# Recurrence and two expert layers on one core: merged visits, reordered VectorE work, and another order of the first phase

**Profile.** The page is one execution under the profiler, slowest core; times in us unless marked ns, Lnnn a source line. Parts: engine busy times, 40 slices in busy tenths (PEclk is TensorE's granted clock), DMA queues, the critical chain, the costliest instruction groups (busy, mean ns, idle before and its releaser), DMA issues.

```text
span 1000.1 us, 24303 instructions
## 1 busy us (share of the span) xinstructions
PE 975.8 (98%) x10230; PEld 788.7 (79%) x10230; DVE 605.6 (61%) x1479; ACT 406.0 (41%) x700; POOL 39.6 (4%) x54
## 2 busy tenths in 40 slices
PE   5989999999999999999999999999999999999998
PEld 5778788777777877787778888888888888888887
DVE  6879878888778777869645774433434334334332
ACT  4647534343434434433444553333333333333332
POOL 5710000000000000000000000000000000000000
PEclk8789999999999999999999999999999999999999
DMA  6521331012101300110003411001010010000000
GB/s 216 192 86 46 94 111 55 18 34 83 53 18 34 102 34 26 34 44 32 3 12 125 161 63 65 0 1 64 1 64 1 1 64 1 23 9 1 33 1 32
DMA packets 28844, 50.75 MB, mean 51 GB/s; under 512 B 2368, under 2 KB 17728, under 8 KB 28736
## 3 DMA queue, kind: packets, MB, share of 16 engines
q1 hardware_dynamic: 28736, 49.19, 15.1%
HBM read 39.75 MB, written 9.44 MB: 49 GB/s over the span
## 4 chain that ended last, share of the span: by engine, by line
PE 79%; DVE 10%; ACT 6%; issue 5%; DMA 1%; SPq 0%; DVEq 0%; ACTq 0%
PE psum L1253 34%; PE psum L1227 32%; PE psum L997 3%; ACT u_sb L749 2%; DVE act_g L1536 2%; DVE act_g L1541 2%; PE psum L1121 1%; PE psum L1129 1%; ACT g_hi L836 1%; PE psum L965 1%; DVE tmp L1396 1%; PE psum L1116 1%; DVE x_inv L1400 1%; PE psum L1082 1%; DVE gram_or_states L1476 1%
## 5 line engine op out<-in xcount | busy, mean ns | idle before, releaser
L1227 PE MATMUL psum<-x_hi,w 128*128 128x512 f32 x1152 | 394.3, 395 | 0.0
L1253 PE MATMUL psum<-g_hi,w 128*128 128x512 f32 x1152 | 391.5, 395 | 0.0
L1253 PEld LDWEIGHTS psum<-g_hi,w 128*128 128x128 f32 x1152 | 216.1, 188 | 50.0 <-issue 2.0
L1547 DVE TENSOR_TENSOR g_lo<-act_g,g_hi 128x512 fp32r<-128x512 f32 x192 | 132.5, 690 | 201.4 <-ACT g_hi L836 201.3
L1227 PEld LDWEIGHTS psum<-x_hi,w 128*128 128x128 f32 x1152 | 216.1, 188 | 48.4 <-issue 0.2
L1253 PE MATMUL psum<-g_lo,w 128*128 128x512 f32 x576 | 224.6, 390 | 0.0
L1227 PE MATMUL psum<-x_lo,w 128*128 128x512 f32 x576 | 224.5, 390 | 0.0
L836 ACT ACTIVATE g_hi<-act_g 128x512 fp32r<-128x512 f32 x192 | 121.3, 632 | 244.9 <-PE psum L1253 194.2
L823 ACT ACTIVATE act_g<-act_g,half 128x512 f32<-128x512 f32 x87 | 63.0, 724 | 187.2 <-DVE act_g L1536 187.2
L1541 DVE TENSOR_TENSOR act_g<-act_g 128x512 f32<-128x512 f32 x96 | 66.4, 691 | 112.6 <-ACT act_g L829 112.6
L1253 PEld LDWEIGHTS psum<-g_lo,w 128*128 128x128 f32 x576 | 108.2, 188 | 21.0
(11 more groups left out here) (128 smaller groups left out, 633.9 us busy)
## 6 DMA issues: line engine op xcount, KB each, us to landing
kt_sb<-in_k_t SPq DMA_DIRECT2D x24, 256.0 KB, 4.4
qt_sb<-in_q_t SPq DMA_DIRECT2D x24, 256.0 KB, 3.5
ring<-in_v_s SPq DMA_DIRECT2D x24, 192.0 KB, 2.8
between_layers<-y_out SPq DMA_DIRECT2D x6, 768.0 KB, 3.9
x_sb<-between_layers SPq DMA_DIRECT2D x6, 768.0 KB, 5.6
result<-y_out SPq DMA_DIRECT2D x5, 768.0 KB, 3.9
gram_or_states<-in_k_s SPq DMA_DIRECT2D x15, 192.0 KB, 2.5
wi_st<-in_w_in SPq DMA_DIRECT2D x7, 384.0 KB, 3.7
```

The source lines that it names most:

```text
L1227: ins = pe.matmul(h_ps[n % 2][:, :], w_in_part(layer, f // GW, part)[:, kt, fs], x[:, kt, :], start=(kt == 0 and j == 0), stop=(kt == KT - ...
L1253: ins = pe.matmul(acc[kt][:, :], w_out_part(layer, f // GW, part)[:, f % GW, ds], g[n % 2][:, :], start=(f == 0 and j == 0), stop=(f == NF ...
L1547: dve.tensor_tensor(g_lo[n % 2][:, :], act_g[n % 2][:, :], g_hi[n % 2][:, :].bitcast(F32), ALU.subtract).then_inc(g_lo_ready, 1)
```

**Timings so far.**

| what | value |
|---|---|
| time, median of 3 runs | 1000.73 us (998.84 to 1001.04) |
| the profiled execution: its own time, its span | 1001.78 us, 1000.1 us |
| mean granted TensorE clock | 0.988 |
| TensorE busy | 975.8 us (98%) |
| VectorE busy | 605.6 us (61%) |
| ScalarE busy | 406.0 us (41%) |
| VectorE busy in 105 to 560 us of the span | 348.59 of 455.00 us |
| TensorE busy, granted clock, 50 to 54 us | 1.79 of 4.00 us, 0.92 |
| TensorE busy, granted clock, 54 to 58 us | 3.05 of 4.00 us, 0.50 |
| TensorE busy, granted clock, 58 to 62 us | 4.00 of 4.00 us, 0.72 |
| nine matmuls of a first product in tile 2, from 239.43 us | 2.04 us |

**Reference program.**

```python
def _attn_ref(q, k, v, beta):                  # batch 4, heads 8, seq 768, head_dim 48
    k_n = k / (np.linalg.norm(k, axis=-1, keepdims=True) + 1e-06)
    state = np.zeros((B, H, D, D))
    for t in range(S):
        y[:, :, t] = np.einsum('bhd,bhde->bhe', q[:, :, t], state)
        v_old = np.einsum('bhde,bhd->bhe', state, k_n[:, :, t])
        state = state + beta[:, :, t] * np.einsum('bhd,bhe->bhde', k_n[:, :, t], v[:, :, t] - v_old)
    return y

def _moe_ref(x, w_in, w_out):                  # 3072 tokens, 384 -> 2048 -> 384
    h = x @ w_in
    g = np.where(h >= 1, h, np.where(h <= -1, 0.0, (h + 1) ** 2 / 4.0))
    return g @ w_out

def _moe2_ref(x, w_in, w_out):                 # the same sizes
    r = np.maximum(x @ w_in, 0.0)
    return (r * r) @ w_out

y = _attn_ref(q, k, v, beta)                   # then (batch, time) rows of 8 * 48 features
result = _moe2_ref(_moe_ref(y, ...), ...)
```

**Change tried.**

- Tiles 1 to 4: the keys by queries of items 0, 1 and 2 move from steps 2, 4 and 5 to steps 5, 7 and 9, where they follow `substitute` on TensorE, and their masks follow the residual on VectorE. The two halves of `change_by_rows` stand together behind the second product; before, the second half stood in the next first product.
- VectorE scales the next block's values behind a residual and not ahead of it. The next chunk's inverse starts a step later in these tiles, and its diagonals are taken in the second half of their step.
- ScalarE copies one of a solve's four results ahead of g_hi and three behind it in these tiles; before, all four stood ahead.
- Tile 0: residuals, solves and products stand one step later, the first outputs too.
- Ahead of the loop: three items of keys by queries stand ahead of the diagonal blocks of chunk 1 on TensorE; there are fewer and other filler matmuls; VectorE does chunk 1's norm work behind the last copy of u, and half of the low parts of x behind the start of chunk 1's inverse.
- One item's queries get a buffer of their own; the key rows get three buffers in place of four.

The diff, cut to its core:

```diff
         kn_loaded = [sem(f"kn_loaded{i}") for i in range(2)]
         kn_first_loaded = [sem(f"kn_first_loaded{i}") for i in range(2)]
         v_loaded = [sem(f"v_loaded{i}") for i in range(RING)]
@@ -282,7 +300,7 @@
         y_done = sem("y_done")
         state_ready = sem("state_ready")
         other_zero = sem("other_zero")
-        ks_loaded = [sem(f"ks_loaded{i}") for i in range(RING)]
+        ks_loaded = [sem(f"ks_loaded{i}") for i in range(KEY_ROWS)]
         u_rows_ready = sem("u_rows_ready")
         change_done = sem("change_done")
...
         running_ready = sem("running_ready")
@@ -313,7 +331,8 @@
         SHORT_PIECES = (0, 5, 8, 11, 14, 17, 20, 23, 27, BLK - 1)
         EARLY = 3
         BY_POOL = EARLY + 1
-        SHORT = 14
+        SHORT = 10
+        FILLED = (22, 23, 24, 25, 26, 28, 30)
         AHEAD = 3
         FIRST_PIECES = (AHEAD, 5, 7, 9, 11, 12, 14, 15, 17, 18, 20, 21, 23, 25, 26, 28, 29, BLK - 1)
         CROWDED = 9
@@ -353,31 +372,31 @@
             return u_sb[0:rows, head // 2, at:at + D]
 
         def solve_at(t, f):
+
+            if t + 1 >= NC:
+                return None
+            if t == 0:
+                return NB + f - 10 if 10 <= f < 10 + NB else None
+            return NB * (t + 1) + (f - 6) // 2 if f in (6, 8, 10, 12) else None
+
+        def residual_at(t, f):
 
             if t + 1 >= NC:
                 return None
             if t == 0:
                 return NB + f - 9 if 9 <= f < 9 + NB else None
-            return NB * (t + 1) + (f - 6) // 2 if f in (6, 8, 10, 12) else None
-
-        def residual_at(t, f):
-
-            if t + 1 >= NC:
-                return None
-            if t == 0:
-                return NB + f - 8 if 8 <= f < 8 + NB else None
             return NB * (t + 1) + (f - 5) // 2 if f in (5, 7, 9, 11) else None
 
         def scaled_at(t, f):
 
-            k = solve_at(t, f)
+            k = residual_at(t, f)
             if k is not None:
                 return k + 1 if k % NB < NB - 1 else None
-            return NB * (t + 1) if t + 1 < NC and f == (7 if t == 0 else 4) else None
+            return NB * (t + 1) if t + 1 < NC and f == (8 if t == 0 else 4) else None
 
         def products_at(t, f):
 
-            at = {9: 0, 10: 1, 11: 2, 14: 3} if t == 0 else {2: 0, 4: 1, 5: 2, 14: 3}
+            at = {10: 0, 11: 1, 12: 2, 13: 3} if t == 0 else {5: 0, 7: 1, 9: 2, 14: 3}
             return B * (t + 1) + at[f] if t + 1 < NC and f in at else None
 
         def blocks_of(n):
@@ -395,7 +414,7 @@
 
         def outputs_at(t, f):
 
-            at = {13: 0, 15: 2}
+            at = {13 if t else 14: 0, 15: 2}
             return B * (t + 1) + at[f] if t + 1 < NC and f in at else None
 
         def change_at(t, f):
@@ -412,8 +431,8 @@
 
         def inverse_at(t, f):
 
-            n, at = (t + 2, f - 7) if t and f >= 7 else (t + 1, f + 9)
-            if t == 0 or t == 1 and f < 7:
+            n, at = (t + 2, f - 8) if t and f >= 8 else (t + 1, f + 8)
+            if t == 0 or t == 1 and f < 8:
                 n, at = 2, t * NF + f - 9
             return (n, at) if n < NC and 0 <= at <= 14 else (None, None)
 
...
@@ -483,11 +506,12 @@
                 sp.dma_start(kn_sb[:, m % 2, :, :], k_n[m // B][:, heads(m % B), :]).then_inc(kn_loaded[m % 2], 16)
 
             def load_ks(k):
-                if k < (BY_BLOCK + 1) * NB:
-                    sp.wait_ge(first_s_done, HALVES * (NB - 1))
+                nth = changes_to(*divmod(k, NB))
+                if nth < KEY_ROWS:
+                    sp.wait_ge(y_done, BY_BLOCK * B)
                 else:
-                    sp.wait_ge(change_done, 2 * B * (changes_to(*divmod(k, NB)) - RING + 1))
-                sp.dma_start(ks_sb[k % RING].rearrange("p h e -> p (h e)"), k_s[k]).then_inc(ks_loaded[k % RING], 16)
+                    sp.wait_ge(change_done, 2 * B * (nth - KEY_ROWS + 1))
+                sp.dma_start(ks_sb[nth % KEY_ROWS].rearrange("p h e -> p (h e)"), k_s[k]).then_inc(ks_loaded[nth % KEY_ROWS], 16)
 
             def load_v(k):
                 if k < 2 * NB:
...
@@ -855,15 +883,20 @@
                 if changed_at(t, f) is not None:
                     solved_rows(changed_at(t, f))
                 k = solve_at(t, f)
-                if k is not None:
+                if k is not None and not t:
                     for b in range(B):
                         solved(k, b)
+                if k is not None and t:
+                    solved(k, 0)
                 if f == NF - 1 and t + 1 < NTT:
                     beside(t, f)
                     x_high(0, t + 1)
                     g_high(n)
                 else:
                     g_high(n)
+                    if k is not None and t:
+                        for b in range(1, B):
+                            solved(k, b)
                     beside(t, f)
                 if t == 0 and change_at(t, f) in (0, 2):
                     first_states(change_at(t, f))
@@ -887,14 +920,17 @@
             for m in range(B):
                 gram_out(m)
             split_weights(0, 0, 0)
+            kq_out(0)
             split_weights(0, 0, 1)
+            kq_out(1)
             split_weights(0, 1, 0)
+            kq_out(2)
             gd_out(1, 0)
+            kq_out(3)
+            split_weights(0, 1, 1)
+            gram_out(B)
             gd_out(1, 1)
-            split_weights(0, 1, 1)
-            for m in range(B):
-                kq_out(m)
-            for m in range(B, 2 * B):
+            for m in range(B + 1, 2 * B):
                 gram_out(m)
             split_weights(0, 2, 0)
             split_weights(0, 2, 1)
...
@@ -1141,18 +1172,17 @@
 
                 n, i = divmod(k, NB)
                 pe.wait_ge(u_rows_ready, changes_to(n, i) + 1)
-                pe.wait_ge(ks_loaded[k % RING], 16 * (n - BY_BLOCK + 1))
-                if i:
-                    pe.wait_ge(running_ready, 2 * changes_to(n, i))
-                else:
-                    pe.wait_ge(kq_ready, 2 * (B * n + B - 1))
+                at_turn, slot = divmod(changes_to(n, i), KEY_ROWS)
+                pe.wait_ge(ks_loaded[slot], 16 * (at_turn + 1))
+                wait(pe, running_ready, 2 * changes_to(n, i))
+                pe.wait_ge(kq_ready, 2 * (B * n + min(i + 1, B - 1)))
                 wait(pe, change_done, 2 * B * changes_to(n, i) + B * turn)
                 for a in range(HP):
                     for hp in range(2):
                         for b in (turn, turn + 2):
                             rows = block_rows(b)
                             at = (turn * HP + a) * D
-                            ins = pe.matmul(change_ps(b)[hp * DP:hp * DP + D, at:at + D], ks_sb[k % RING][rows, 2 * a + hp, :],
+                            ins = pe.matmul(change_ps(b)[hp * DP:hp * DP + D, at:at + D], ks_sb[slot][rows, 2 * a + hp, :],
                                             u_rows[rows, 2 * a + hp, :], start=True, stop=True)
                             if a == HP - 1:
                                 ins.then_inc(change_done, 1)
...
@@ -1226,8 +1256,6 @@
                     for j, (part, x) in enumerate(((HIGH, x_high), (HIGH, x_low), (LOW, x_high))):
                         ins = pe.matmul(h_ps[n % 2][:, :], w_in_part(layer, f // GW, part)[:, kt, fs], x[:, kt, :],
                                         start=(kt == 0 and j == 0), stop=(kt == KT - 1 and j == 2))
-                    if kt == 0 and n < STEPS and f and changed_at(t, f - 1) is not None:
-                        change_by_rows(changed_at(t, f - 1), 1)
                 ins.then_inc(h_done, 1)
 
             def second_product(n):
@@ -1261,22 +1289,24 @@
                 first_grams_of(b)
             for m in range(B):
                 gram_of(m)
-            for hp in range(2):
-                diagonals_of(1, hp)
-            for m in range(B):
+            for m in range(B - 1):
                 keys_by_queries(m)
-            for m in range(B, 2 * B):
+            diagonals_of(1, 0)
+            keys_by_queries(B - 1)
+            gram_of(B)
+            diagonals_of(1, 1)
+            for m in range(B + 1, 2 * B):
                 gram_of(m)
             pe.wait_ge(mask_ready, 2)
             pe.wait_ge(eye_ready, 2)
+            pe.wait_ge(gd_ready, 2)
             for _ in range(SHORT):
                 pe.matmul(spare_ps[0:BLK, 0:BLK], eye[:, 0:BLK], later[:, 0:BLK], start=True, stop=True)
-            for j in range(27, BLK - 1, 2):
+            for j in FILLED:
                 pe.wait_ge(inv_chain, inv_count(j))
                 keep_busy(3 * P, spare_ps)
             pe.wait_ge(inv_chain, CH)
             keep_busy(4 * P, spare_ps)
-            keep_busy(3 * P, spare_ps)
             for part in range(HALVES):
                 first_solve(0, part)
             for k in range(1, NB):
@@ -1305,8 +1335,11 @@
                     second_product(n - 1)
                 if residual_at(t, f) is not None:
                     substitute(residual_at(t, f))
```

(110 more changed lines are left out.)

**Predicted.** TensorE was taken to bound the first layer; savings of 4.5 + 4 + 2 + 0.5 = 11 us from 1000.7 gave 989.7, forecast as 990 us. Expected range 982 to 997 us, with a chance of 0.9 for faster by over 0.2%.

**Outcome.** New time over old: 1.0192, so slower.

The changed kernel takes 1019.41 us (median of 4 runs, 1017.94 to 1021.68) against 1000.88 us before. The ratio of the means is 1.0192, with a 95% interval from 1.0168 to 1.0215: it is slower, by some 18.5 us.

A forecast was written before the change was run, and what follows sets the result against it.

The forecast's parts named there:

- keeps a crowded VectorE: Tiles 1 to 4: said of VectorE in each tile, beside the 4 us counted as won from TensorE's waits.
- way to slower: Steps 5, 7, 9: masks behind residuals hold TensorE 0.75 us more in 12 steps, 1003 us; slower by over 0.2%: 0.05.
- The residual waits in tiles 1 to 4, 4 us: Tiles 1 to 4: TensorE waits 12 times for the residual, 7.2 us; earlier residuals, changes and states win 4 us.
- Keys by queries in one visit with `substitute`, 2 us: Twelve visits of keys by queries merged, some 0.2 us of borders each, 2.4 us, of which 2 counted.
- Both halves of a change together, 0.5 us won: Fifteen changes cut out of the product's middle; second half waits for the first's completion; 0.5 us won in all.
- Ahead of the loop, 4.5 us: Before the loop: norm work moved behind the recurrence 1.9 us, a filler about 1 us, the clock 1.5 us; together 4.5.
- the norm work: Ahead of the loop: chunk 1's norm work, between a residual and the last copy of u, moves behind the recurrence: 1.9 us.
- the clock: Ahead of the loop: with a shorter gap the granted clock may stay up for the outputs; at most 3.4 us, 1.5 counted.
- cap of eight output pieces of 0.85 us: Outputs ahead of the loop: eight pieces of 0.85 us would halve if the clock stays up, at most 3.4 us.
- The filler that was to be saved, 1 us: Ahead of the loop: one filler of 384 columns before the first solve goes, about 1 us.

The follow-up runs named there:

- both repairs: The changed kernel with the next chunk's inverse started at step 7 again and item 7's queries asked for ahead of tile 0: 996.25 us, 0.9951 of before.

**Why the prediction was wrong.**

The forecast was 990 us, from 11 us of savings; measured was 1019.4 us. Savings came, but new waits of TensorE, which the forecast had at nothing, cost 23 us with the low clock behind them.

**The main cause.** Two new waits of TensorE. The change moves the start of the next chunk's inverse one step later, so that its result is turned (transposed by VectorE into xc) in step 6, behind the clamp (VectorE's first operation on the step's first product) of the very step whose solve needs it: TensorE waits 2.9, 2.8 and 4.0 us in tiles 2 to 4, and the clock that falls behind each wait costs 1.5, 1.6 and 2.0 us more (tile times with and without the wait: 98.64 and 94.29, 98.71 and 94.30, 96.74 and 90.73 us). With the inverse's start put back alone the kernel took 1005.2 us, 14.2 less. And it puts tile 0's last solve and the next item's keys by queries in one step, while the transfer of those queries stands in SyncE's order behind a load that waits for that solve: 6.3 us. With that one transfer issued earlier, and nothing else, the kernel took 1011.7 us, 7.8 less. With both, 996.25 us, 23.2 less, and 4.3 less than the kernel before took beside it (1000.5). A smaller part was lost at tile 0's first residual: it stands behind a transpose of the next chunk's diagonals and makes TensorE wait 3.7 us (2.0 before, behind the transpose of xc). VectorE in the changed kernel:

```profile
104.06 1.92 DVE L1394 STREAM_TRANSPOSE diag<-gd 128x1024 f32<-128x1024 f32 x1
...
107.85 0.55 DVE L1458 TENSOR_TENSOR ring<-ring,psum 128x384 f32<-128x384 f32 x1
```

With tile 0's places put back too the kernel took 992.9 us, against 1001.6 for the kernel before beside it: 8.7 of the 11 us that were forecast.

**The step that failed.** The prediction summed what the change takes away, 4.5 + 4 + 2 + 0.5 us, and priced no new wait, though the diff moves two producers later: the inverse by one step, and tile 0's chain. It wrote of VectorE that each tile "keeps a crowded VectorE" and, in its way to slower, that masks add to some steps: both are questions of load. In tiles 2 and 3 load was not the limit: VectorE stood idle 0.3 us there for TensorE's first product just ahead of the clamp and the late transpose. It was order: the transpose in step 6 cannot start before the clamp, nor the clamp before the first product. In tile 4 alone, where VectorE was busy without a break from 486 to 490 us, load added to it: the wait was 4.0 us in place of 2.9. The order of SyncE's stream was not looked at at all.

**The way to slower that was named.** It was the masks, now behind the residuals (1.4 us each by the forecast, 1.3 in the trace), which would hold TensorE 0.75 us more in each of 12 steps, for 1003 us. The runs refute it. With the first mask moved a step earlier the kernel took 1019.9 us and the waits for xc were 9.3 us in place of 9.6; with the masks left and the inverse put back the waits for xc were gone and none for a residual had come in tiles 1 to 4.

**The residual waits in tiles 1 to 4, 4 us.** About right. All 12 waits came to 7.2 us, but 2.0 of it was tile 0's; tiles 1 to 3 had 1.6 us each and tile 4 0.3, 5.1 in all, and all of it is gone in the changed kernel. Which of the moves did it, the scaling behind the residual, the earlier changes or the copies of u behind g_hi, no run tells.

**Keys by queries in one visit with `substitute`, 2 us.** It fits, though no run tests it alone. The first matmul of a visit still starts 0.31 us after the last of a product and the next product still has 0.34 us at its head, but once where it was twice. Tiles 1 to 3 take 94.3 us in place of 96.5 where none of the new long waits stands in them. These 2.2 us are a sum of both signs: 1.6 for the residual's waits, 0.6 for three saved visits of 0.2 us, 0.2 to 0.3 for a wait for ScalarE's copy of the diagonal blocks that is gone too, less 0.5 for four merged changes (next point); some 0.2 us is left over.

**Both halves of a change together, 0.5 us won.** Wrong in sign. The second half must wait for the first one's completion, 0.26 us each time, 15 times, 3.9 us. From the first half to the start of the next second product it was 290.06 to 293.46 us before, 3.40 us, and with both repairs 298.57 to 302.10 us, 3.53 us:

```profile
298.57 0.57 PE L1187 MATMUL psum<-gram_or_states 32*48 32x48 f32 x32
299.40 0.57 PE L1187 MATMUL psum<-gram_or_states 32*48 32x48 f32 x32 [0.26 <-PE psum L1187]
299.91 0.50 PE L1259 MATMUL psum<-x_hi,w 128*128 128x512 f32 x1
...
302.10 0.39 PE L1283 MATMUL psum<-g_hi,w 128*128 128x512 f32 x1
```

The merged form costs 0.13 us more, 2 us over 15. In tile 4, which had 0.3 us to win from the residuals and 0.6 from the visits, three merged changes take 0.4, and two waits for ScalarE that were not there before take 0.6: 90.73 us against 90.57.

**Ahead of the loop, 4.5 us.** 3.4 us by the two profiled executions, and not sharper than 2 us, since the start of the loop moves by that much from one execution to the next. It came from other parts than were counted. From the first solve to the first output it took 15.0 us before and 12.8 us after: 2.1 us, where the norm work was counted at 1.9. From the first output to the loop it took 7.5 us before and 5.4 us after: 2.1 us, where the clock was counted at 1.5. The clock stayed at 1.00 there, where it had been 0.50 from 54 to 58 us. Its cap of eight output pieces of 0.85 us was too high, since only six took that long; the last two took 0.46 and 0.44 us before as well. The filler that was to be saved, 1 us, was not: the diff puts seven fillers in place of two into the time of the inverse, and takes one away behind it. TensorE, which is busy with chunk 1's products of keys until 34.3 us, runs the fillers from 35.3 to 40.9 us, past 36.7 us, when xc is ready. The first solve started at 40.90 us, against 39.99 before, though the first transfer had landed 5 us sooner in that execution.

**What to carry to other kernels.**

When a diff moves a producer later by one place, find its consumer's place and count what stands between them in each engine's order; a producer that stands in its consumer's own step, behind work that needs that step's inputs, waits for those inputs first, even where its engine has time to spare. Do the same for the queue that issues the transfers: a load inherits the wait of every load ahead of it, so one whose buffer is free early belongs early in the order. Merging two visits saves their borders only if the second does not have to wait for the first one's completion.

**What was not expected of the hardware.**

A wait costs more than its length. Waits of 2.9 and 2.8 us made their tiles 4.4 us longer, one of 4.0 us 6.0 us, because the granted clock then goes to its lower level: 0.50 in a whole window of 4 us, 0.57 to 0.91 in windows that it fills in part. The Trainium skill, on the page TensorE: Matmul & The Clock Gate (What's actually happening), gives the gate that follows TensorE's activity just two levels, 1.2 and 2.4 GHz. The windows agree, since none of them is under 0.50.

The fall isn't fixed by the wait's length. In tile 0 a wait of 2.0 us for the residual, up to 106.00 us, left the clock at 1.00 in the kernel before. In the changed kernel with the inverse, the transfer and tile 0's places all put right, a wait of the same length, up to 102.94 us, was followed by 4 us at 0.57. The windows, of the kernel before, then of the other:

```profile
104.00:108.00 4.00, 2.00 (x81) 1.81 (x81) 4.00 (x6) 1.66 (x4) 0.95 (x1) 1.00 0.00 1
108.00:112.00 4.00, 4.00 (x106) 3.12 (x107) 4.00 (x6) 2.76 (x6) 0.00 (x0) 1.00 0.35 104
...
100.00:104.00 4.00, 2.04 (x73) 1.48 (x73) 4.00 (x6) 1.32 (x3) 0.95 (x1) 1.00 0.00 0
104.00:108.00 4.00, 4.00 (x23) 3.30 (x22) 4.00 (x5) 2.54 (x5) 0.00 (x0) 0.57 0.17 53
```

What decides it is left open.
